# Reordering the opening of an attention and two-expert-layer kernel: masks, banks, sink values and the ring of weight pieces

### What does this kernel compute?

```python
# attention: B=2, H=8, S=768, DH=64; 4 sink keys, window 128
scores = q @ k.T / sqrt(64); keep = (pos < 4) | (0 <= rel < 128)
a = exp(where(keep, scores, -1e9) - max); a = a / (sum(a) + 1e-9)
x = (a @ v)                       # as 1536 x 512
# dense layer: 512 -> 2048 -> 512
h = x @ w_in
x = (max(h, 0) + alpha * min(h, 0)) @ w_out
# 8 experts, capacity 384: 512 -> 1024 -> 512
e = argmax(x @ w_gate); gate = softmax(x @ w_gate)[e]
out = gate * (relu(x @ w1[e]) @ w2[e])   # zero for tokens over the capacity
```

### Which lines change?

It changes only what runs around the opening, in six ways. The masks of a pair are made ahead of the inverse of the row sums of the pair before, and inverse and normalising move from step n+1 to n+2. The first three tiles transpose q and k into banks that the dense layer does not use yet, the sinks of the first two tiles have a bank of their own, and so have the values of tile 1. For these three tiles the q and k of the first pair are split ahead of the other three pairs'. The split of the sinks' values moves from n = 11 to n = 5. The ring has four pieces throughout, and ten pieces are split in the opening. `keep_busy` runs 8 transposes per pair instead of 9, in another bank and at another place.

```diff
-    STG, STG0, FULL0 = 4, 6, 12
+    STG, EARLY = 4, 10
+    OPENING = TPC + 1
+        def q_bank(t):
+            return H_BANK[1] if t < OPENING else P_BANK
+        def k_bank(t):
+            return H_BANK[0] if t < OPENING else S_BANK[1]
+        def sink_bank(t):
+            return Y_BANK[0] if t < TPC else S_BANK[1]
+        def value_bank(t):
+            return Y_BANK[1] if t == 1 else O_BANK
+        def parts_of(t, part):
+            if t >= OPENING:
+                return slice(0, PPT)
+            return slice(0, 1) if part == 0 else slice(1, PPT)
...
-            early = min(max((n + 1) // 2, 0) + (n >= 2), FULL0)
+            early = min(max((n + 1) // 2, 0), EARLY)
...
 # sync
-            for p in range(STG0):
+            for p in range(STG):
                 load_piece(p)
...
-                for p in range(STG0, NP1):
-                    ring = STG0 if p < FULL0 + STG else STG
-                    if split_by(n - 2) <= p - ring < split_by(n - 1):
-                        load_piece(p)
+                for p in range(split_by(n - 2), min(split_by(n - 1), NP1 - STG)):
+                    load_piece(p + STG)
 # gpsimd
-                p = pair_at(n, 1)
+                p = pair_at(n, 2)
                 if p is not None:
                     normalise(p)
 # scalar
+            def qk_high(t):
+                for part in range(1 + (t < OPENING)):
+                    q_high(t, part)
+                    k_high(t, part)
...
                 p = pair_at(n, 0)
                 if p is not None:
                     exp(p)
+                if n in (5, QT * H + H + 3):
+                    v_sink_high(n // (QT * H))
                 t = tile_at(n, H + 3)
                 if t is not None:
-                    if t % QT == 0:
-                        v_sink_high(t // QT)
                     sink_prob_high(t)
 # tensor
             def q_T(t):
                 pe.wait_ge(q_loaded, 16 * (t + 1))
-                if t:
+                if t >= OPENING:
                     pe.wait_ge(probT_evacuated, PPT * t - 2)
+                elif t:
+                    pe.wait_ge(qk_low_split[1][0], t)
...
             def scores(p, c, i):
-                if r == 0:
-                    pe.wait_ge(q_low_split, t + 1)
-                    pe.wait_ge(k_low_split, t + 1)
+                if r == 0 or r == 1 and t < OPENING:
+                    pe.wait_ge(qk_low_split[r][0], t + 1)
+                    pe.wait_ge(qk_low_split[r][1], t + 1)
                 if p:
                     pe.wait_ge(scores_masked, 2 * p)
-                if r == 2 and t:
+                if r == 2 and t > TPC:
                     pe.wait_ge(sink_prob_low_split, t)
...
             def values(p):
-                    if t:
-                        pe.wait_ge(x_low_split, t)
+                    if t >= 2:
+                        pe.wait_ge(x_low_split, t - (t == 2))
...
+                if n < OPEN and n % 2 == 0 and n != TPC * H:
+                    keep_busy(8, Y_BANK[1] if n < H + 6 else H_BANK[1])
                 p = pair_at(n, 4)
                 if p is not None:
                     p_T(p, c, i)
...
-                if n < OPEN:
-                    keep_busy(9 if n % 2 == 0 else 0)
 # vector
-                p = pair_at(n, 1)
-                if p is not None:
-                    inverse(p)
                 if n == 0:
                     dve.wait_ge(constants_made, NCONST)
                 p = pair_at(n, 0)
                 if p is not None:
                     mask_max(p)
+                t = tile_at(n, 0)
+                if t is not None and t < OPENING:
+                    q_low(t, 1)
+                    k_low(t, 1)
+                p = pair_at(n, 2)
+                if p is not None:
+                    inverse(p)
+                if n in (5, QT * H + H + 3):
+                    v_sink_low(n // (QT * H))
                 t = tile_at(n, H + 3)
                 if t is not None:
-                    if t % QT == 0:
-                        v_sink_low(t // QT)
                     sink_prob_low(t)
...
-                    if m == 0:
-                        dve.wait_ge(weights_low_split, FULL0)
```

More of the change, by code:

```diff
@@ L134, in sparse_attention_then_two_expert_layers @@
         at = free = STG2 * PIECE
-        stage = f_view(STG0 * PIECE).rearrange("p (s n) -> p s n", s=STG0)
+        stage = f_view(STG * PIECE).rearrange("p (s n) -> p s n", s=STG)
         at = free
@@ L141, in sparse_attention_then_two_expert_layers @@
         g_neg = f_view(CW)
-        assert at <= free + STG0 * PIECE
+        assert at <= free + F2 + GR * D
         at = 0
@@ L208, in sparse_attention_then_two_expert_layers @@
         k_transposed = sem("k_transposed")
[L209 to L212, removed]
+        qk_high_split = [[sem(f"{x}{part}_high_split") for x in "qk"] for part in range(2)]
+        qk_low_split = [[sem(f"{x}{part}_low_split") for x in "qk"] for part in range(2)]
         scores_done = sem("scores_done")
@@ L227, in sparse_attention_then_two_expert_layers @@
         x_low_split = sem("x_low_split")
-        stage_loaded = [sem(f"stage{i}_loaded") for i in range(STG0)]
+        stage_loaded = [sem(f"stage{i}_loaded") for i in range(STG)]
         expert_stage_loaded = [sem(f"expert_stage{i}_loaded") for i in range(STG2)]
@@ L351, in piece @@
                     src = w_out[i * P:(i + 1) * P, :]
-                slot = p % STG0 if p < FULL0 else (p - FULL0) % STG
-                use = p // STG0 if p < FULL0 else FULL0 // STG0 + (p - FULL0) // STG
-                return src, hf, col, stage[:, slot, :], stage_loaded[slot], 16 * (use + 1)
+                return src, hf, col, stage[:, p % STG, :], stage_loaded[p % STG], 16 * (p // STG + 1)
             e, i = divmod(p - NP1, PPH)
@@ L385, in load_piece @@
                 src, _, _, dst, loaded, _ = piece(p)
-                first, ring = (NP1, STG2) if p >= NP1 else (0, STG0 if p < FULL0 + STG else STG)
+                first, ring = (NP1, STG2) if p >= NP1 else (0, STG)
                 if p >= first + ring:
@@ L618, in weights_high, with q_high @@
                 act.copy(wh[:, hf, col:col + PIECE], staged).then_inc(weights_high_split, 1)
-            def q_high(t):
+            def q_high(t, part):
+                rs_ = parts_of(t, part)
                 act.wait_ge(q_transposed, t + 1)
@@ L623, in q_high, with k_high @@
                     act.wait_ge(scores_done, H * t)
-                act.copy(qT[0][:, :, :], pairs(P_BANK)).then_inc(q_high_split, 1)
-            def k_high(t):
+                if part:
+                    act.wait_ge(qk_low_split[0][0], t + 1)
+                act.copy(qT[0][:, rs_, :], pairs(q_bank(t))[:, rs_, :]).then_inc(qk_high_split[part][0], 1)
+            def k_high(t, part):
+                rs_ = parts_of(t, part)
                 act.wait_ge(k_transposed, t + 1)
-                if t % QT == 0:
-                    act.copy(kT[0][:, :, 2 * P:KW], pairs(S_BANK[1])[:, :, 0:n_sink])
+                if part:
+                    act.wait_ge(qk_low_split[0][1], t + 1)
+                if t % QT == 0 and part == 0:
+                    act.copy(kT[0][:, :, 2 * P:KW], pairs(k_bank(t))[:, :, 0:n_sink])
                 s = t % 2
-                act.copy(kT[0][:, :, s * P:(s + 1) * P], pairs(S_BANK[1])).then_inc(k_high_split, 1)
+                act.copy(kT[0][:, rs_, s * P:(s + 1) * P], pairs(k_bank(t))[:, rs_, :]).then_inc(qk_high_split[part][1], 1)
+            def qk_high(t):
+                for part in range(1 + (t < OPENING)):
+                    q_high(t, part)
+                    k_high(t, part)
             def exp(p):
@@ L653, in sink_prob_high @@
                     act.wait_ge(sink_values_summed, t)
-                act.copy(psT[:, :], S_BANK[1][0:KS, 0:P]).then_inc(sink_prob_high_split, 1)
+                act.copy(psT[:, :], sink_bank(t)[0:KS, 0:P]).then_inc(sink_prob_high_split, 1)
             def v_sink_high(b):
@@ L667, in tile_end @@
                 act.copy(xT[cp][0][:, :, tt * P:(tt + 1) * P],
-                         O_BANK[:, :].rearrange("p (c n) -> p c n", c=KC)).then_inc(x_high_split, 1)
+                         value_bank(t)[:, :].rearrange("p (c n) -> p c n", c=KC)).then_inc(x_high_split, 1)
             def router_exp(t):
@@ L689, in y_out @@
                     act.copy(y_sb[:, tt, :], Y_BANK[tt][:, :]).then_inc(y_evacuated, 1)
-            q_high(0)
-            k_high(0)
+            qk_high(0)
             def step(c, i, n):
@@ L699, in step @@
                 if t is not None:
-                    q_high(t)
-                    k_high(t)
+                    qk_high(t)
                 p = pair_at(n, 4)
@@ L800, in tr, with keep_busy @@
                 return pe.transpose(dst, src, ident[:, :])
-            def keep_busy(k):
+            def keep_busy(k, bank):
                 for _ in range(k):
-                    tr(H_BANK[1][:, 0:P], ident[:, :])
+                    tr(bank[:, 0:P], ident[:, :])
```

(66 more changed lines are left out.)

### Where does the old version spend its time?

How to read it: one execution, slowest core, us unless ns; L and a number is a source line. 1 busy time by engine, 2 the same in 40 slices (tenths; PEclk the granted TensorE clock), 3 DMA queues, 4 the chain that set the end, 5 groups by cost and what they waited for, 6 DMA issues and landing times.

```text
span 662.4 us, 11777 instructions
## 1 busy us (share of the span) xinstructions
PE 599.6 (91%) x3875; PEld 506.2 (76%) x3875; DVE 372.3 (56%) x1133; ACT 286.9 (43%) x681; POOL 158.7 (24%) x213
## 2 busy tenths in 40 slices
PE   7779899999999999999999999929999789859983
PEld 6668788888888888888888898728777667647772
DVE  4657767666567656655664465373943644654410
ACT  4665554433343334333432221233854755565520
POOL 5653222222222222222221000032121321330112
PEclk9899999999999999999999999958999999979997
DMA  7533340201020102010000400195865675966100
GB/s 208 145 81 96 120 120 18 65 17 35 17 64 17 33 17 65 17 33 17 33 17 1 159 1 1 57 288 180 286 235 178 212 231 185 293 210 205 58 33 18
DMA packets 73394, 67.37 MB, mean 102 GB/s; under 512 B 43012, under 2 KB 49172, under 8 KB 73328
## 3 DMA queue, kind: packets, MB, share of 16 engines
q1 hardware_dynamic: 69488, 57.76, 28.1%
q0 software_dynamic: 3840, 8.77, 4.7%
HBM read 57.75 MB, written 12.58 MB: 106 GB/s over the span
## 4 chain that ended last, share of the span: by engine, by line
PE 79%; DVE 6%; issue 6%; ACT 5%; DMA 1%; POOL 1%; ACTq 0%; DVEq 0%; POOLq 0%
PE bank L810 21%; PE bank L812 20%; PE bank L811 20%; PE bank L800 8%; PE bank L847 4%; PE bank L873 4%; ACT fw L639 2%; PE bank L941 1%; DVE wl L1085 1%; ACT wh L618 1%; DMA fw<-y_scratch,v_or_route 1%; DVE rw L1103 1%; PE bank L887 1%; ACT rw L624 0%; DVE fw L1257 0%
## 5 line engine op out<-in xcount | busy, mean ns | idle before, releaser
L810 PE MATMUL bank<-wh,rw 128*128 128x512 f32 x416 | 169.7, 408 | 10.7 <-issue 6.2
L812 PE MATMUL bank<-wh,rw 128*128 128x512 f32 x416 | 163.9, 394 | 0.0
L811 PE MATMUL bank<-wl,rw 128*128 128x512 f32 x416 | 163.8, 394 | 0.0
L1085 DVE TENSOR_TENSOR wl<-fw,wh 128x512 fp32r<-128x512 f32 x160 | 100.3, 686 | 36.7 <-ACT wh L618 34.8
L810 PE MATMUL bank<-rw,wh 128*128 128x256 f32 x384 | 113.2, 295 | 0.0
L812 PE MATMUL bank<-rw,wl 128*128 128x256 f32 x384 | 108.7, 283 | 0.0
L811 PE MATMUL bank<-rw,wh 128*128 128x256 f32 x384 | 108.6, 283 | 0.0
L720 ACT CAST rw<-fw 128x256 fp32r<-128x256 f32 x96 | 39.0, 406 | 150.8 <-DVE fw L1262 150.7
L810 PEld LDWEIGHTS bank<-wh,rw 128*128 128x128 f32 x416 | 79.1, 190 | 28.1 <-issue 13.1
L812 PEld LDWEIGHTS bank<-wh,rw 128*128 128x128 f32 x416 | 78.8, 189 | 17.6
L618 ACT CAST wh<-fw 128x512 fp32r<-128x512 f32 x160 | 87.9, 619 | 5.6 <-DMA fw<-in_moe_w_dram 2.5
(11 more groups left out here) (140 smaller groups left out, 670.6 us busy)
## 6 DMA issues: line engine op xcount, KB each, us to landing
fw<-in_moe_w_dram SPq DMA_DIRECT2D x128, 256.0 KB
fw<-in_moe_w_in_dram SPq DMA_DIRECT2D x16, 256.0 KB, 3.4
fw<-in_moe_w_out_dram SPq DMA_DIRECT2D x16, 256.0 KB, 2.9
o_sb<-in_q_dram SPq DMA_DIRECT2D x12, 256.0 KB, 3.4
o_sb<-in_k_dram SPq DMA_DIRECT2D x12, 256.0 KB, 4.1
y_scratch<-fw SPq DMA_DIRECT2D x12, 256.0 KB, 2.1
out_dram<-v_or_route SPq DMA_DIRECT2D x12, 256.0 KB, 3.0
v_raw<-in_v_dram SPq DMA_DIRECT2D x11, 256.0 KB, 3.1
```

What stands on the lines that cost most here:

```text
L810: pe.matmul(dst, ah, bh, start=start, stop=False, skip_group_check=True)
L811: pe.matmul(dst, ah, bl, start=False, stop=False, skip_group_check=True)
L812: return pe.matmul(dst, al, bh, start=False, stop=stop, skip_group_check=True)
L1085: dve.tensor_tensor(wl[:, hf, col:col + PIECE], staged, f32(wh[:, hf, col:col + PIECE]), ALU.subtract).then_inc(weights_low_split, 1)
```

### How fast was the old version?

| | before |
|---|---|
| median of 3 runs | 667.24 us (666.74 to 668.3) |
| the profiled execution's own time | 664.13 us |
| its span | 662.4 us |
| mean granted TensorE clock | 0.964 |
| TensorE busy | 599.6 us (91%) |
| VectorE busy | 372.3 us (56%) |
| ScalarE busy | 286.9 us (43%) |
| GpSimd busy | 158.7 us (24%) |
| TensorE busy, 10 to 20 us and 20 to 30 us | 6.87 and 7.22 us of 10 |
| TensorE busy, 50 to 60 us and 60 to 70 us | 10.00 and 9.88 us of 10 |

### What did the forecast say?

Up to the first hidden product a chain through three engines, 2.8 us a turn, was taken to bind. Gains of 6.0 less 5.3 lost gave about 0.7 us at pair 11, slightly less wait behind: 666.2 us, range 662.5 to 669.5.

### Did it help?

New time over old: 1.0093, so slower.

| | before | after |
|---|---|---|
| median | 666.99 us (4 runs) | 671.77 us (4 runs) |
| ratio after to before, 95% interval | | 1.0093 (1.0060 to 1.0126) |
| span of the profiled execution | 662.4 us | 669.7 us |
| mean granted TensorE clock | 0.964 | 0.953 |

What follows compares the result with a forecast made beforehand.

Steps and rivals of the forecast that it cites:

- The early split of the sinks' values: Opening, step 11 to 5: ScalarE, then VectorE, wait for 24 loads; mask of pair 3 at 22.6 us, 5.3 us lost.
- The gains behind it: Masks of pairs 3 to 11: separate banks, fewer weight pieces and tile 2's split take about 6.0 us off 33.3.
- the turn from pair 5 to 6: Turn into pair 6 in the opening: the sinks' own bank takes about 1.2 us from it.
- The later inverse: Opening: the inverse runs beside the chain, so moving it behind the next mask gives little while a weight piece shares the step.
- The way to the other side that the prediction named: Opening: TensorE idles, its clock falls, turns stay at 3.5 us or more; pair 11 2.5 us later, time 669.7 us.
- the turn from pair 6 to 7: Opening: a bank for the second tile's values ends their wait for the first tile's split; 5.96 to 4.0 us.
- The first mask: Before pair 3: splitting the first pair ahead saves 0.6 us, which the wait for the sinks' loads swallows.
- The two weight pieces moved into the first chunk: First chunk: TensorE is the limit there, so the two moved pieces cost nothing.

### Why was the prediction wrong?

The main cause of the measured outcome is that the change splits the sinks' values six steps early, before they can be there. VectorE stood 6.63 us for it and the first mask of pair 3 came at 21.95 us instead of 17.32. Moving that split alone in the kernel before cost 1.2% (673.8 us, 1.0118); putting it back alone in the kernel after took 1.0093 to 1.0017 (667.3 us). The prediction had this loss, and set a larger gain against it; the gain is what did not come. Below, a turn is the time from the first mask of one pair to that of the next.

- **The early split of the sinks' values: right, and priced well.** The prediction said that the 24 loads would be issued by about 19 us and landed near 20.8, and that pair 3 would be masked at about 22.6 us, 5.3 us late. They were issued by 18.9 us, the last landed at 19.96, and the mask came at 21.95, 4.6 us late. The Trainium skill, in "DMA: Bandwidth & Descriptors", section "Rules for kernel authors", says to issue a transfer early, compute, and wait on its semaphore late. This case agrees: no engine waited for the same loads at step 11, and at step 5 ScalarE stood 4.31 us for them and VectorE 6.63 us behind ScalarE.

- **The gains behind it: this is the step that failed.** The prediction took 6.0 us off the 33.3 us of the eight turns from pair 3 to pair 11. They took 33.1, so 5.8 us are missing. With the sinks' split and the inverse both put back these turns took 31.0 us, and with the idle transposes that the change leaves out at step 16 put in as well 29.6 us. So about 2 us of the 5.8 go with the first two together and 1.5 us with the third. The last 2.3 us did not come even then: that kernel gains 3.7 us over the one before, not 6.0. About half of these 2.3 us is the sinks' split, which stands again in the turn from pair 5 to 6 there (an estimate: in the kernel before, moving it out of that turn shortened the turn from 4.39 to 3.24 us); for the rest the gains were sized too large.

- **The later inverse, which the prediction priced at about nothing.** It said that moving the inverse behind the next mask "gives little". GpSimd's normalising (2.0 to 2.5 us a pair) hangs on the inverse; on it hang the pair's transposes on TensorE, ScalarE's copy of them, and the exponentials of two pairs on, because the copy stands ahead of them in ScalarE's program. At a new tile the inverse now also stood behind most of the q and k split. With the sinks' split alone put back, the turn from pair 5 to 6 was 6.22 us, the eight turns took 35.0 us, and pair 11 was masked at 52.01 us. With the inverse and the normalising put back to their old step too, that turn was 4.65 us, the eight turns took 31.0 us, pair 11 came at 47.31, 4.7 us earlier, and the time was 664.4 us (0.9972, against 1.0017; these two intervals overlap). How much of the 4.7 us is the delay of the inverse, and how much the clock, was not separated: from 17 to 50 us the mean granted clock was 0.75 with the later inverse and 0.95 with the earlier one.

- **A term that was left out: step 16 without idle transposes.** The change leaves them out there, since their bank holds the third tile's q. TensorE's clock then fell to its lower level in the next turns, and the turn from pair 9 to pair 10 took 5.69 us even with the two other parts put back. With eight transposes in that step too it took 3.94 us, pair 11 came 1.57 us earlier, and the time was 660.8 us (0.9925). The prediction does not mention this gap, nor that there are eight transposes per pair instead of nine.

- **The way to the other side that the prediction named: its signs came, its cause is not borne out.** It said that TensorE would idle through the wait, its clock fall and the turns stay at 3.5 us or more, for 669.7 us. The granted clock was 0.50 from 25 to 29 us, where six score products took 1.02 us instead of 0.62; the turns averaged 4.1 us, and the time was 671.8 us. But the turns averaged 4.2 us in the kernel before, and 4.4 us in the kernel after with the sinks' split, and so the wait, put back. And in the kernel before with the early split alone the clock also fell, to 0.50 from 25 to 29 us, while the eight turns took 32.4 us, less than the 33.3 without it. So the wait and the clock behind it do not by themselves keep the turns long. The Trainium skill says in "TensorE: Matmul & The Clock Gate", section "What's actually happening", that the slow state is the default and activity lifts it. These traces agree as to the second half: in the kernel after the clock was 0.50 from 25 to 29 us and 1.00 from 33 to 41 us, after two stretches with 3.54 and 3.75 us of work in four. No trace here shows what it is by default: all begin at 1.00.

- **The single turns.** The banks did what they were to do: the turn from pair 6 to 7 fell from 5.96 to 3.54 us (4.0 forecast). The first mask came at 7.47 instead of 8.30 us (0.6 us forecast), but this is not clear of the scatter: in the six kernels that split the first pair ahead it came at 7.42 to 8.12 us, and in the kernel before with only the sinks' split moved at 8.02. The turn from pair 5 to 6 was 4.66 us (3.2 forecast, 4.39 before). The chain of waits that leads into the mask of pair 6 runs through TensorE at the lower clock, 0.95 us of score products and 2.34 us of transposes, and not through the inverse. With the split put back the clock was 1.00 there once the inverse was back as well, and the turn was 4.65 all the same: now the sinks' split itself, 0.52 us on ScalarE and 0.72 on VectorE, stood in its chain. The turn from pair 9 to 10 grew from 3.09 to 5.91 us; that is the gap at step 16.

- **The two weight pieces moved into the first chunk cost little, as forecast.** From the mask of pair 12 to that of pair 17 it is 40.65 us before and 41.20 after, in one trace each; no run moved them alone.

The account at the mask of pair 11: 55.03 us after; 52.01 with the sinks' split back; 47.31 with the inverse back too; 45.74 with the gap in the idle transposes filled; 50.62 in the kernel before. So the other parts of the change (banks, first pair ahead, ring) are worth 3 to 5 us there, and three details took more than that back. The times follow the masks only roughly: filling the gap brought pair 11 forward by 1.57 us and lowered the median by 3.6.

What stays open: the inverse was put back only together with the sinks' split, so its price beside the early split is not measured; the gap in step 16 was filled only where both were back; and no run issued the sinks' loads earlier and kept the early split.

### What carries over to other kernels?

An operation that is moved for one engine's sake has to be followed to whoever waits for it: here an inverse of 0.3 us, which its own engine did not wait for, was at the head of 2.5 us of GpSimd, transposes, a copy and the exponentials two pairs on. A wait placed in a program that runs in order stops everything behind it, so before moving a consumer earlier, look when its last load lands, not when its first is issued. And filler work that keeps TensorE's clock up deserves a look at every step in which it is left out: here one step without it cost 1.57 us in the opening.

### What did the runs show of the hardware?

Two things were unexpected. In the kernel with the sinks' split and the inverse put back, the granted clock fell although no idle time of TensorE's matmuls between 33 and 37 us was longer than about 1.5 us: it was busy for 1.87 us of the four, and the next stretch had 0.58; with eight idle transposes more it was busy for 2.69 us and stayed at 1.00. The busy time of one such stretch does not decide it alone: in the same kernel 2.44 us of work from 17 to 21 us was followed by 1.00, and with the sinks' split alone put back 2.39 us from 37 to 41 us was followed by 0.50. And the 24 loads of the sinks' values, 1 KB each, took SyncE 8.11 us to issue, 0.34 us each, while the last of them landed 1.39 us after its issue began: with these small loads most of the wait was the issue, not the transfer.
